# Experts of a routed layer: a second bank for the second product, another place for the load of the rows, weights' parts two pieces at once

## What was changed

The product y gets two banks, used in turn by the tile's number, so that TensorE waits for the sum of the tile before the last, and VectorE makes that sum after the first low part of hT instead of ahead of it. The rows for the sum of tile i are asked for in the tile's own turn of SyncE's loop, ahead of the rows of tile i + 2, and no longer in the turn before it; the load of the first tile's rows at the start goes away. From the third expert on, the high and the low parts of the weights are taken two pieces at once where their buffers lie side by side; the buffers are declared as larger tensors at the same places.

```diff
@@ buffers of the weights' raw pieces and parts @@
-    e_raw_low = [route_mem.put(f"e_raw{4 + i}", [P, FE]) for i in range(4)]
+    e_raw_low = route_mem.put("e_raw_low", [P, 4, FE])
...
-    e_raw = [piece(f"e_raw{i}", tensor_at[i] + 3 * slot_bytes, F32) for i in range(4)] + e_raw_low
+    e_raw_high = nc.alloc_sbuf_tensor_at("e_raw_high", [P, DC, SLOTS * DM], F32, offset=w_at)
...
-    ew = [[[piece(f"e0_{part}{i}", tensor_at[2 * (i // DC) + part] + (5 + 2 * (i % DC)) * slot_bytes) for i in range(NR)]
-           for part in range(2)],
-          [[piece(f"e1_{part}{i}", homes[part * NR + i]) for i in range(NR)] for part in range(2)]]
+    e0 = [[nc.alloc_sbuf_tensor_at(f"e0_{part}{m}", [P, DC, FE], F32R, offset=tensor_at[2 * m + part] + 5 * slot_bytes)
+           for m in range(2)] for part in range(2)]
+    e1_hi = nc.alloc_sbuf_tensor_at("e1_hi", [P, NR, FE], F32R, offset=homes[0])
+    e1_lo = [piece(f"e1_lo{i}", homes[NR + i]) for i in range(2)]
+    e1_lo23 = nc.alloc_sbuf_tensor_at("e1_lo23", [P, 2, FE], F32R, offset=homes[NR + 2])
+    e1_lo_w2 = nc.alloc_sbuf_tensor_at("e1_lo_w2", [P, DC, SLOTS * DM], F32R, offset=w_at)
...
+    def raw_of(i, n=1):
+
+        a = e_raw_high[:, i:i + n, 3 * DM:3 * DM + FE] if i < DC else e_raw_low[:, i - DC:i - DC + n, :]
+        return a if n > 1 else a.rearrange("p n f -> p (n f)")
+
+    def part_at(e, part, i, n=1):
+
+        if e % 2 and part and i < 2:
+            return e1_lo[i][:]
+        if e % 2 == 0:
+            a = e0[part][i // DC][:, i % DC:i % DC + n, :]
+        elif part == 0:
+            a = e1_hi[:, i:i + n, :]
+        else:
+            a = e1_lo23[:, i - 2:i - 2 + n, :] if i < DC else e1_lo_w2[:, i - DC:i - DC + n, 0:FE]
+        return a if n > 1 else a.rearrange("p n f -> p (n f)")
@@ the weights' parts @@
+        def take_high_pair(act, e, i):
+            for n in (i, i + 1):
+                act.wait_ge(e_in[n], 16 * e + 16)
+            nc.scalar.activation(part_at(e, 0, i, 2), raw_of(i, 2), ACT.Copy).then_inc(hi_done, 2)
+
+        def take_low_pair(e, i):
+            return nc.vector.tensor_tensor(part_at(e, 1, i, 2), raw_of(i, 2), part_at(e, 0, i, 2).bitcast(F32), ALU.subtract)
@@ experts @@
-            p_y = ps("pe_y", [P, DM])
+            p_y = ps("pe_y", [P, 2, DM])
...
+            def in_pairs(e, i):
+                return e > 1 and (e % 2 == 0 or i >= 2)
@@ experts, SyncE @@
-                sp.dma_start(e_kept[:, 0, :], lists[0:P, :]).then_inc(kept_in, 16)
                 sp.wait_ge(lo_done, NR)
...
                 def load_next(i):
+                    load_kept(i)
                     load_tile(i + 2)
-                    load_kept(i + 1)
...
-                sp.wait_ge(kept_in, 16 * last + 16)
+                sp.wait_ge(kept_in, 16 * last)
@@ experts, TensorE @@
-                    result_ready.wait(pe, i + 1)
+                    result_ready.wait(pe, i)
                     pe.wait_ge(lo_done, NR * e + NR)
+                    y = p_y[:, bass.ds(i % 2, 1), :].rearrange("p a n -> p (a n)")
...
-                            last = nc.tensor.matmul(p_y[:], hT[ph][:, f, :], w2_p(e, pw, f),
+                            last = nc.tensor.matmul(y, hT[ph][:, f, :], w2_p(e, pw, f),
@@ experts, ScalarE @@
+                def take_highs(e, pieces):
+                    for i in pieces:
+                        if not in_pairs(e, i):
+                            take_high(act, e, i)
+                        elif i % 2 == 0:
+                            take_high_pair(act, e, i)
+
...
-                        for i in W2_PIECES[3:] if e == 0 else W2_PIECES:
-                            take_high(act, e + 1, i)
+                        take_highs(e + 1, W2_PIECES[3:] if e == 0 else W2_PIECES)
                     if e + 2 < NE:
                         h_ready.wait(act, 2 * bound(act, e + 1))
-                        for i in W1_PIECES:
-                            take_high(act, e + 2, i)
+                        take_highs(e + 2, W1_PIECES)
@@ experts, VectorE @@
                     for i in pieces:
-                        dve.wait_ge(hi_done, NR * (e - 1) + i + 1)
-                        take_low(e, i).then_inc(lo_done, 1)
+                        if not in_pairs(e, i):
+                            dve.wait_ge(hi_done, NR * (e - 1) + i + 1)
+                            take_low(e, i).then_inc(lo_done, 1)
+                        elif i % 2 == 0:
+                            dve.wait_ge(hi_done, NR * (e - 1) + i + 2)
+                            take_low_pair(e, i).then_inc(lo_done, 2)
...
-                    nc.vector.scalar_tensor_tensor(out=result[:], in0=p_y[:], scalar=gate[:, 0:1],
+                    nc.vector.scalar_tensor_tensor(out=result[:], in0=p_y[:, bass.ds((i + 2) % 2, 1), :].rearrange("p a n -> p (a n)"), scalar=gate[:, 0:1],
...
                 def tile(i):
-                    take_result(i - 1)
                     for half in range(2):
...
                         if half == 0:
+                            take_result(i - 1)
                             low_xT(i + 1)
 
                     e_done.wait(dve, i + 1)
+                    result_ready.wait(dve, i + 1)
```

More of the change, by code:

```diff
@@ L285, in load_piece @@
             if i < DC:
-                sp.dma_start(e_raw[i][:], w1_v[e * DC + i]).then_inc(e_in[i], 16)
+                sp.dma_start(raw_of(i), w1_v[e * DC + i]).then_inc(e_in[i], 16)
             else:
-                sp.dma_start(e_raw[i][:].rearrange("p (t n) -> p t n", t=2), w2_v[e * DC + i - DC]).then_inc(e_in[i], 16)
+                sp.dma_start(raw_of(i).rearrange("p (t n) -> p t n", t=2), w2_v[e * DC + i - DC]).then_inc(e_in[i], 16)
         def take_high(act, e, i):
             act.wait_ge(e_in[i], 16 * e + 16)
-            nc.scalar.activation(ew[e % 2][0][i][:], e_raw[i][:], ACT.Copy).then_inc(hi_done, 1)
+            nc.scalar.activation(part_at(e, 0, i), raw_of(i), ACT.Copy).then_inc(hi_done, 1)
         def take_low(e, i):
-            return nc.vector.tensor_tensor(ew[e % 2][1][i][:], e_raw[i][:], ew[e % 2][0][i][:].bitcast(F32), ALU.subtract)
+            return nc.vector.tensor_tensor(part_at(e, 1, i), raw_of(i), part_at(e, 0, i).bitcast(F32), ALU.subtract)
+        def take_high_pair(act, e, i):
[4 more added lines that the diff above has]
+            return nc.vector.tensor_tensor(part_at(e, 1, i, 2), raw_of(i, 2), part_at(e, 0, i, 2).bitcast(F32), ALU.subtract)
         def pad(eng, e):
@@ L543, in _ @@
                 for i in range(4):
-                    sp.dma_start(e_raw[4 + i][:], gate_rows[:, i * GQ * NE:(i + 1) * GQ * NE].to_broadcast([P, GQ * NE])
+                    sp.dma_start(e_raw_low[:, i, :], gate_rows[:, i * GQ * NE:(i + 1) * GQ * NE].to_broadcast([P, GQ * NE])
                                  ).then_inc(gate_in[i], 16)
@@ L1078, in first_high @@
                     act.wait_ge(e_in[i], 16)
-                    nc.scalar.activation(ew[0][0][i][:], e_raw[i][:], ACT.Copy).then_inc(first_hi, 1)
+                    nc.scalar.activation(part_at(0, 0, i), raw_of(i), ACT.Copy).then_inc(first_hi, 1)
                 copy_qT(0, 0)
@@ L1310, in turn_gate @@
                     nc.vector.tensor_copy(w_score[:, 1:1 + NE, i * GQ:(i + 1) * GQ],
-                                          e_raw[4 + i][:].rearrange("p (d e) -> p e d", e=NE)).then_inc(turned, 1)
+                                          e_raw_low[:, i, :].rearrange("p (d e) -> p e d", e=NE)).then_inc(turned, 1)
                 def add_y(b):
@@ L1645, in w1_p @@
             def w1_p(e, part, ch, half):
-                return ew[e % 2][part][ch][:, half * 512:(half + 1) * 512]
+                return part_at(e, part, ch)[:, half * 512:(half + 1) * 512]
             def w2_p(e, part, f):
-                return ew[e % 2][part][DC + f // 2][:, (f % 2) * DM:(f % 2 + 1) * DM]
+                return part_at(e, part, DC + f // 2)[:, (f % 2) * DM:(f % 2 + 1) * DM]
+            def in_pairs(e, i):
+                return e > 1 and (e % 2 == 0 or i >= 2)
             def bound(eng, e):
```

## The computation

```python
def _moe2_ref(x, w_skip, w_gate, w1, w2):      # x: 4608 x 512, eight experts, 512 -> 1024 -> 512
    do_compute = x @ w_skip > 0
    out = x.copy()
    xc = x[do_compute]
    logits = xc @ w_gate
    e_idx = np.argmax(logits, axis=1)
    ...                                        # gate_w: softmax of the logits, at the chosen expert
    for e in range(E):
        mask = e_idx == e
        h = np.maximum(xc[mask] @ w1[e], 0.0)
        y[mask] = gate_w[mask, None] * (h @ w2[e])
    out[do_compute] = xc + y
    return out
```

## Where the time went without the edit

| | before |
|---|---|
| time, median of 3 runs | 1369.77 us (1364.85 to 1369.93) |
| profiled execution: its time / its span | 1367.11 / 1365.5 us |
| TensorE busy | 1311.6 us, 96% of the span |
| VectorE busy | 710.8 us, 52% |
| ScalarE busy | 487.0 us, 36% |
| the experts | from about 994 us to the end |

### Its profile

One profiled execution on the slowest core, in us unless ns is written; L12 is line 12 of the kernel. 1 busy time (PEld: TensorE's weight loads), 2 busy tenths in 40 slices (PEclk: granted clock), 3 DMA queues, 4 the chain that ended last, 5 costly groups with the idle time before them and its releaser, 6 DMA issues. The chain is left out here.

```text
span 1365.5 us, 20344 instructions
## 1 busy us (share of the span) xinstructions
PE 1311.6 (96%) x6984; PEld 1131.1 (83%) x6984; DVE 710.8 (52%) x1691; ACT 487.0 (36%) x951; POOL 244.8 (18%) x249
## 2 busy tenths in 40 slices
PE   5799999999999999999999999999779999999997
PEld 4678888888888999999999999999667888888776
DVE  6846545456331227655576555765866222222833
ACT  4555545455453422222222222222445222223722
POOL 4834353241210200000000000000211011001010
PEclk9999999999999999999999999999889999999999
DMA  8654664444322570322013331121587221222741
GB/s 222 192 153 129 180 163 137 135 130 128 93 76 87 180 290 24 117 104 93 31 63 104 117 117 59 49 95 71 178 311 285 78 65 60 70 64 63 283 135 49
DMA packets 139760, 170.06 MB, mean 125 GB/s; under 512 B 45506, under 2 KB 90562, under 8 KB 139680
## 3 DMA queue, kind: packets, MB, share of 16 engines
q1 hardware_dynamic: 134000, 154.93, 36.1%
q0 software_dynamic: 5680, 14.08, 2.7%
HBM read 116.89 MB, written 56.98 MB: 127 GB/s over the span
## 5 line engine op out<-in xcount | busy, mean ns | idle before, releaser
L1228 DVE TENSOR_TENSOR g_lo<-g_full,g_hi 128x384 fp32r<-128x384 f32 x192 | 120.0, 625 | 279.4 <-ACT g_hi L1064 279.4
L767 PE MATMUL p_h<-x_hi,win_hi 128*128 128x384 f32 x768 | 264.7, 345 | 0.5 <-DVE x_lo L1223 0.5
L767 PE MATMUL p_h<-x_hi,win_lo 128*128 128x384 f32 x768 | 259.2, 338 | 0.0
L767 PE MATMUL p_h<-x_lo,win_hi 128*128 128x384 f32 x768 | 258.1, 336 | 0.0
L1062 ACT ACTIVATE g_full<-p_h 128x384 f32<-128x384 f32 x192 | 94.1, 490 | 416.1 <-PE p_h L767 415.9
L797 PE MATMUL p_y<-wout_hi,g_hi 128*128 128x512 f32 x576 | 230.9, 401 | 0.0
L797 PE MATMUL p_y<-wout_hi,g_lo 128*128 128x512 f32 x576 | 227.3, 395 | 0.0
L797 PE MATMUL p_y<-wout_lo,g_hi 128*128 128x512 f32 x576 | 226.7, 394 | 0.0
L1328 DVE CUSTOM_DVE_ANT_0 product<-rows,w_score 128x512 f32<-128x512 f32 x297 | 186.6, 686 | 0.0
L1753 PE MATMUL pe_y<-e,hT 128*128 128x512 f32 x672 | 170.1, 402 | 3.2 <-DVE hT L1826 3.2
L1742 PE MATMUL pe_h<-e,exT 128*128 128x512 f32 x672 | 169.7, 402 | 1.5 <-DVE exT L1812 1.5
(11 more groups left out here) (169 smaller groups left out, 1367.0 us busy)
## 6 DMA issues: line engine op xcount, KB each, us to landing
e_raw<-in_moe_w SPq DMA_DIRECT2D x64, 512.0 KB, 6.1
xT_hi<-x_hi SPq DMA_DIRECT2D x24, 384.0 KB, 3.3
xT_lo<-x_lo SPq DMA_DIRECT2D x24, 384.0 KB, 3.9
y_half<-y_sb SPq DMA_DIRECT2D x12, 768.0 KB, 4.4
x_hi<-xT_hi SPq DMA_DIRECT2D x12, 768.0 KB, 6.0
x_lo<-xT_lo SPq DMA_DIRECT2D x12, 768.0 KB, 7.5
rows<-y_half SPq DMA_DIRECT2D x12, 768.0 KB, 4.6
out<-rows SPq DMA_DIRECT2D x12, 768.0 KB, 3.7
```

What stands on the lines that cost most here:

```text
L767: last = nc.tensor.matmul(p_h[s % 2][:, 0:BT], win[pw][:, slot, ch * P:(ch + 1) * P], x[px][:, ch, cols], start=ch == 0 and i == 0, stop=c ...
L1228: nc.vector.tensor_tensor(g[s % G_RING][1][:], g_full[s % 2][:], g[s % G_RING][0][:].bitcast(F32), ALU.subtract).then_inc(g_lo_done, 1)
```

## Timing with the edit

The edit cost 1.9% of the run time.

| | before | after |
|---|---|---|
| time, median of 5 runs each | 1369.49 us (1364.85 to 1369.93) | 1393.06 us (1390.84 to 1394.58) |
| ratio after / before, 95% interval | | 1.0188 [1.0174, 1.0201] |
| profiled execution: its time / its span | 1367.11 / 1365.5 us | 1394.58 / 1392.9 us |
| TensorE busy | 1311.6 us, 96% | 1318.4 us, 95% |
| VectorE busy | 710.8 us, 52% | 709.8 us, 51% |

What follows compares the result with a forecast made beforehand. TensorE bounds the long expert, VectorE's subtractions the one-tile experts. Five late starts of about 3 us (15 us) less 2 to 3 us gain give about 12 us more: 1381 us, between 1366 and 1391 us.

Steps and rivals of the forecast that it cites:

- the first term: Rows for the sum landing late at the five one-tile experts: about 3 us each, 15 us in all.
- the second: Gain from bank and pairs around one-tile experts: some 0.4 us in each of about six short intervals, 2 to 3 us.
- The main cause: SyncE asks for the sum's rows behind eight weight pieces, so ScalarE starts the next high parts about 3 us late.
- The first step that failed: Rows asked for some 11 us after the first high part, landing at about 17 us, wanted at 14 us.
- The gain of 2 to 3 us: Saving in about six short intervals: 0.74 us off VectorE's chain, 0.3 us from pairs, less about 0.7 us.
- 0.74 us off VectorE's chain: Sum with the gate leaves the chain ahead of hT's part on which the second product waits, saving 0.74 us.
- about 0.4 us lost an interval: Pairs save perhaps 0.3 us of 9.17 us of subtractions; the first waits about 0.7 us more for its high part.
- The strongest way to the other side: Weights no longer held behind the rows drain early enough that rows land in time; only the gain is left, 1366 us.

## Afterwards

### Why the prediction was right in direction and in its main mechanism, and too small in size

Forecast were 1381 us, 11.5 us more than before: some 15 us lost by rows that come late, less 2 to 3 us gained by the bank and the pairs. Measured were 1393.06 us, 23.6 us more (25.4 us against later runs of the kernel before), above the range that was given. The runs showed 18.5 us for the rows, and a loss of 6.9 us for the rest where a gain was forecast: of about 13 us missed, 3.5 us lie in the first term and over 9 us in the second.

**The main cause was named: the rows for the sum come too late.** The prediction said that SyncE would now ask for these rows behind eight weight pieces, that ScalarE's exponential of the gate, which reads them, would wait for them, and that in each of the five experts of one tile everything behind it would start later. Shown: with this move alone, in the kernel before, the time rises by 17.6 us, from 1367.66 to 1385.23 us; with this move alone taken out of the change it falls by 18.5 us, from 1393.06 to 1374.61 us. In the trace of the change ScalarE waits for these rows at those five experts, 25.1 us in all (and once more, 5.4 us, in the first tile of the long expert, where TensorE has no gap behind it).

**The first step that failed: the wait was sized at 3 us and measured 5.0 us.** The prediction had the rows asked for 11 us after ScalarE begins the first high part of the next weights, landing at 17 us. In the trace of the change, at the fifth expert, the last subtraction ends after 11.0 us, the rows are asked for after 14.5 us, and the exponential runs after 19.0 us. The sum for the asking left out what SyncE does between the last subtraction and this load. In the chain that ended last in the kernel after (start us, us, what), here ahead of the third expert's tile, it is plain:

```profile
1040.05 2.28 DVE e_lo L324
...
1042.35 0.33 SPq L307
...
1042.72 0.43 SPq L307
...
1043.21 0.27 SPq L1684
...
1044.48 0.27 SPq L1702
...
1045.47 4.70 DMA e_kept<-lists
```

The subtraction ends at 1042.33 us. SyncE issues the last two pieces of weights (0.33 and 0.43 us), then reads loop bounds and row numbers into registers, and issues the load only at 1045.47 us, 3.1 us later. On the other hand the landing was taken as some 6 us, and took 4.7 us here. That bytes ahead in the queue delay the rows holds: with a quarter of the weights' bytes ahead of them they land after 2.7 us and the kernel takes 1381.12 us. The Trainium skill says in "DMA: Bandwidth & Descriptors", section "Queues, rings and completion order", that on each DMA engine descriptors are consumed in ring order; by that, rows issued behind weights from the same sequencer start behind them, and the trace agrees (4.6 us to landing at the fifth and sixth expert in the change, 2.7 us with a quarter of the bytes).

**The gain of 2 to 3 us that was set against it did not come.** This is the second step that failed, and the larger part of the miss. With the rows' load put back, where the whole expected gain should have been seen, the kernel was 6.9 us slower than before. Two terms make it up; an interval below is the time from the exponential of one tile to that of the next:

- The second bank was counted as 0.74 us off VectorE's chain in every short interval. Two intervals in a row did shrink, from 14.0 to 13.5 us. What was not followed is who waits for the sum. Placed behind the first low part of hT (h transposed), it lets GpSimd store the result later; GpSimd reads the next token number only when that store is done; SyncE waits for this read before it loads the next rows, and sends the weights behind them. So with the bank alone (no pairs, the rows' load put back) the weights left 9.2 us after the exponential where before it was 5.8 us, and one expert later ScalarE waited for them: the interval there took 17.3 us, and the kernel 1370.76 us, 3.1 us more than before. With the sum put back at the start of the tile, and the bank kept, it was 1368.57 us: 2.2 us lie in the place of the sum, and 0.9 us are left, whose cause stays open.
- The pairs were counted as about 0.4 us lost an interval (0.3 us saved on the subtractions, 0.7 us lost at the first). They cost 3.9 us by the medians, with the rows' load put back (1374.61 us against 1370.76 us), and 3.2 us over the six short intervals of the two traces. In the trace of the change four pairs of subtractions take 8.90 us (1298.72 to 1307.62 us), which saves 0.27 us of the 9.17 us, while the first waits 1.11 us for its high part where it waited 0.21 us: 0.6 us an interval, some 3.7 us for six. ScalarE also waits longer for pieces of weights with the pairs (7.4 us against 4.9 us without); whether that comes from the larger steps in which raw buffers come free, no run here separates.

**The strongest way to the other side was wrong.** It was that weights no longer held behind the rows would drain in time for the rows. They did go earlier (4.3 us after the first high part, before 5.6 us), but the rows were asked for 14.5 us after the first high part, later than the 14.1 us at which ScalarE was ready for them, whatever the queue held: even with a quarter of the bytes ahead the kernel was 13.5 us slower than before.

In sum, with one part after the other taken out of the change: 18.5 us come from the rows' load, 3.9 us from the pairs, 2.2 us from the later place of the sum and 0.9 us from what else the bank brings, together, but for rounding, the 25.4 us against the later runs of the kernel before. They add up by the way they are taken; what checks the largest of them is that the same move alone, in the kernel before, cost 17.6 us.

### What to carry to other kernels

When a load moves within a sequencer's program, price its new place by everything that stands ahead of it there: the waits of the loads before it, the register reads of the loop, and the bytes in the queue; and compare that with the moment at which its first reader wants it. When an operation moves within an engine's order, follow its result through the other engines as far as the next load: a sum that is off TensorE's path can still set when weights leave. An instruction made twice as long delayed its first consumer here by 0.9 us, nearly the length of one of the instructions that it joins, while a pair saved under 0.1 us where the instructions ran back to back.

### What the runs showed of the hardware

The register work of SyncE between two loads is not small: in the kernel after, 2.3 us pass from the end of the last weight issue (1043.15 us) to the issue of the rows (1045.47 us), and the chain shows no wait on another engine in them.

Joining two pieces saved little on either engine when the instructions ran back to back: eight subtractions of 128x1024 took 9.17 us and four of 128x2048 took 8.90 us; eight copies of 128x1024 on ScalarE took 7.68 us and two of 128x2048 took 3.71 us, which is 7.42 us for four.

The longer gaps on TensorE also lowered its granted clock. The windows view of the kernel after, ahead of, just behind and somewhat after a gap of 5.03 us (the third number from the end is the granted clock):

```profile
1299.50:1304.50 5.00, 0.02 (x1) 0.00 (x0) 5.00 (x3) 4.99 (x4) 0.00 (x0) 0.72 0.39 130
1304.55:1306.70 2.15, 2.15 (x7) 1.91 (x8) 2.15 (x2) 0.60 (x1) 0.00 (x0) 0.50 1.05 402
1309.00:1313.00 4.00, 4.00 (x21) 3.29 (x21) 1.38 (x2) 1.37 (x3) 0.98 (x1) 1.00 1.02 384
```

In the gap the mean is 0.72, just behind it 0.50, which is the lower of the two levels (1.2 GHz), and by 1309 us it is 1.00 again. The four transposes of hT behind the gap took 1.12 us, where they took 0.66 us behind the short gaps of the kernel before. The last subtraction ended at 1307.62 us only, so most of this slower work ran while VectorE was still the one to wait for, and the chain that ended last went on from there over SyncE and the rows, not over TensorE.
